# Another order for the first weights, the first convolution and the first windows of a three-layer kernel

### What is the reference?

```python
out = np.einsum('hk,bskhg->bshg', softmax(weight), x_unf)      # 7-tap convolution, per head
gate = 1.0 / (1.0 + np.exp(-(x @ w_gate)))                     # 192 -> 1536
x1 = (gate * (x @ w_val)) @ w_out1                             # 1536 -> 192
h = x1 @ w_in                                                  # 192 -> 2048
g = (a[0] + a[1]*h + a[2]*h**2 + a[3]*h**3) / (1 + |b0|*|h| + |b1|*h**2 + 1e-6)
out = g @ w_out2                                               # 2048 -> 192
```

### Which lines change?

It touches the order of the start only; the arithmetic is the same. Numbers like L414 in rows of the changed kernel are its own lines.

- Up weights are cut anew (`cuts`): gate and val into the first 384 columns (window 0's) and the other 1152, in into two of 1024. Out 1 gets the `seed` buffer, so that it needn't wait for a free one.
- SyncE loads gate 0, val 0, gate 1, then chunk 1's x, in and out 2; ScalarE's own DMA queue loads val 1 and out 1.
- Chunk 0's convolution runs over the tail block first (256 columns), then over the main blocks (512). ScalarE, not DMA, doubles chunk 0's tail (`double_first_tail`). VectorE, not GpSimd, makes chunk 0's main low part.
- The splits of the weight pieces are placed anew (`split_in`): val 1 and out 1 in window 1, in in window 3 of period 0, out 2 in window 0 of period 1.
- TensorE's order changes in period 0 and in window 0 of period 1 (`ramping`). There, ScalarE's `round_x0_main` and GpSimd's `split_x0_main` move ahead as well.
- `FRAC_RING = 2` becomes `HIGH_RING = 2` and `LOW_RING = 2`.

```diff
+        cuts = {"gate": (0, G_TILES * P, d_ff1), "val": (0, G_TILES * P, d_ff1), "in": (0, d_ff2 // 2, d_ff2)}
...
+        def ramping(i, w):
+            return isinstance(i, int) and WINDOWS * i + w < H_BEHIND
...
-            "gate": (denom, d_ff1), "val": (numer, d_ff1), "out1": (denom, tiles1 * d_model),
+            "gate": (denom, d_ff1), "val": (numer, d_ff1), "out1": (seed, tiles1 * d_model),
...
-        in_period0 = {1: ("out1",), 2: ("in",), 3: ("out2",)}
+        split_in = {(0, 1): [("val", 1), ("out1", 0)], (0, 3): [("in", 0), ("in", 1)], (1, 0): [("out2", 0)]}
...
+            load_piece(sp, "gate", 0)
+            load_piece(sp, "val", 0)
+            load_piece(sp, "gate", 1)
+            load_x(1)
+            sp.wait_ge(w_low_done, split_count("gate", 1))
+            load_piece(sp, "in", 0)
+            load_piece(sp, "in", 1)
+            sp.wait_ge(w_low_done, split_count("val", 1))
+            load_piece(sp, "out2", 0)
...
+                    if isinstance(i, int) and i == 0:
+                        up_gate(i, w, 0)
+                        up_gate(i, w, 1)
+                        up_gate(i, w, 2)
+                        up_val(i, w, 0)
+                        up_val(i, w, 1)
+                        up_val(i, w, 2)
+                        down_gated(*one, 0)
+                        down_gated(*one, 1)
+                        down_gated(*one, 2)
+                    elif ramping(i, w):
+                        up_gate(i, w, 0)
+                        up_gate(i, w, 1)
+                        up_gate(i, w, 2)
+                        up_val(i, w, 0)
+                        down_gated(*one, 0)
+                        down_gated(*one, 1)
+                        down_gated(*one, 2)
+                        up_val(i, w, 1)
+                        up_val(i, w, 2)
...
+            def double_first_tail():
+                act.wait_ge(conv0_tail_step, taps)
+                for copy in range(2):
+                    for half in range(2):
+                        nc.scalar.activation(tail_twice[copy * tail:(copy + 1) * tail, half * HALF:(half + 1) * HALF],
+                                             conv[half * tail:(half + 1) * tail, BLOCKS - 1],
+                                             ACT.Copy).then_inc(tail0_copied, 1)
+                act.wait_ge(tail0_copied, 4)
...
-            for name, n in first_pieces:
-                round_weights(name, n)
-            round_x0_main(0)
-            round_x0_tail(0)
-            for name, n in split_order[len(first_pieces):]:
-                if name in ("gate", "val"):
-                    round_weights(name, n)
+            round_weights("gate", 0)
+            load_piece(act, "val", 1)
+            load_piece(act, "out1", 0)
+            double_first_tail()
+            round_x0_tail(0)
+            round_weights("val", 0)
+            round_x0_main(0)
+            round_weights("gate", 1)
...
+                    if w == 0 and ramping(i, w) and is_chunk(i) and not (isinstance(i, int) and i == 0):
+                        round_x0_main(i)
                     round_gated(*one, 0)
...
+                    for name, n in pieces(i, w):
+                        if name != "out1":
+                            round_weights(name, n)
                     round_gated(*one, 1)
                     round_gated(*one, 2)
+                    if ("out1", 0) in pieces(i, w):
+                        round_weights("out1", 0)
```

More of the change, by code:

```diff
@@ L199, in build @@
         first_col = {"gate": 0, "val": d_ff1, "in": 2 * d_ff1}
-        split_order = [(name, n) for n in range(n_up1) for name in ("gate", "val")]
-        split_order += [("out1", 0)] + [("in", n) for n in range(n_up2)] + [("out2", 0)]
+        split_order = [("gate", 0), ("val", 0), ("gate", 1), ("val", 1), ("out1", 0), ("in", 0), ("in", 1), ("out2", 0)]
         def split_count(name, n):
@@ L208, in up_piece @@
             raw, cols = stage[name]
-            c = n * PIECE
-            return raw[:, c:c + PIECE], raw[0:tail, cols + c:cols + c + PIECE], first_col[name] + c
+            start, end = cuts[name][n:n + 2]
+            return (raw[:, start:end], raw[0:tail, cols + start:cols + end],
+                    slice(first_col[name] + start, first_col[name] + end))
         def down_piece(name):
@@ L215, in down_piece, with pieces, load_piece @@
             return dst, raw[:, 0:cols].rearrange("p (t n) -> p t n", t=tiles)
-        in_period0 = {1: ("out1",), 2: ("in",), 3: ("out2",)}
+        split_in = {(0, 1): [("val", 1), ("out1", 0)], (0, 3): [("in", 0), ("in", 1)], (1, 0): [("out2", 0)]}
+        def pieces(i, w):
+            return split_in.get((i, w), ()) if isinstance(i, int) else ()
+        def load_piece(eng, name, n):
+            src = {"gate": w_gate, "val": w_val, "in": w_in, "out1": w_out1, "out2": w_out2}[name]
+            if name in first_col:
+                main, tail_rows, _ = up_piece(name, n)
+                start, end = cuts[name][n:n + 2]
+                eng.dma_start(main, src[0:P, start:end]).then_inc(raw_in[name, n], 16)
+                eng.dma_start(tail_rows, src[P:d_model, start:end]).then_inc(raw_in[name, n], 16)
+            else:
+                eng.dma_start(down_piece(name)[1], src.rearrange("(t p) n -> p t n", p=P)).then_inc(raw_in[name, n], 16)
         @block.sync
@@ L525, in period @@
                     exp(*one, 0)
-                    if w == 0 and is_chunk(i) and not (isinstance(i, int) and i == 0):
+                    if w == 0 and not ramping(i, w) and is_chunk(i) and not (isinstance(i, int) and i == 0):
                         round_x0_main(i)
@@ L566, in period @@
                     one, two = before(i, w, 1), before(i, w, 2)
+                    if w == 0 and ramping(i, w) and is_chunk(i) and not (isinstance(i, int) and i == 0):
+                        split_x0_main(i)
                     low_fraction(*two, 0)
@@ L598, in conv_tap @@
                         dve.wait_ge(x_in, 16 * (chunk + 1))
-                        after(dve, x0_main_low, chunk)
-                        after(dve, tail_in, 64 * chunk)
+                        dve.wait_ge(x0_main_low, chunk)
+                        after(dve, tail_in, 64 * (chunk - 1))
+                        if isinstance(chunk, int) and chunk == 1:
+                            dve.wait_ge(tail0_copied, 4)
                         nc.vector.tensor_scalar(conv[:], shifted, tap_w[:, 0:1], None, ALU.mult).then_inc(conv_step, 1)
@@ L731, in period @@
                     gate(*one, 2)
+                    if w > 0:
+                        for name, n in pieces(i, w):
+                            split_weights(name, n)
                     if w == 1:
```

130 lines of the change are left out of this document (57 added, 73 removed).

### Where does the old version spend its time?

One profiled execution on the slowest core, in us unless ns is written; L12 is line 12 of the kernel. 1 busy time (PEld: TensorE's weight loads), 2 busy tenths in 40 slices (PEclk: granted clock), 3 DMA queues, 4 the chain that ended last, 5 costly groups with the idle time before them and its releaser, 6 DMA issues.

```text
span 1408.2 us, 16896 instructions
## 1 busy us (share of the span) xinstructions
PE 1293.7 (92%) x5440; PEld 1032.7 (73%) x5440; DVE 1252.8 (89%) x1198; ACT 1123.0 (80%) x1283; POOL 639.3 (45%) x340
## 2 busy tenths in 40 slices
PE   2789999999999999999999999999999999999673
PEld 1567777777777777777877777787777777787452
DVE  6647999999999999999999999999999999988896
ACT  4358988888888888888888888888888888988552
POOL 0333445445545553554455444545454454444333
PEclk9899999999999999999999999999999999999887
DMA  4200001010000001010000101000010100000000
GB/s 141 80 19 0 20 3 29 1 31 0 19 11 7 23 0 30 0 30 0 11 19 0 30 0 30 0 11 19 0 30 0 30 0 11 8 8 4 0 12 11
DMA packets 17176, 23.93 MB, mean 17 GB/s; under 512 B 2432, under 2 KB 10112, under 8 KB 17152
## 3 DMA queue, kind: packets, MB, share of 16 engines
q1 hardware_dynamic: 17152, 23.62, 6.1%
HBM read 13.13 MB, written 6.29 MB: 14 GB/s over the span
## 4 chain that ended last, share of the span: by engine, by line
PE 57%; DVE 18%; issue 9%; POOL 8%; ACT 5%; DMA 1%; DVEq 0%; POOLq 0%; SPq 0%; ACTq 0%
POOL frac_low L559 8%; PE up_ps L281 7%; PE up_ps L282 7%; PE up_ps L283 7%; PE up_ps L285 7%; PE up_ps L284 6%; PE acc_main L288 5%; DVE denom L710 5%; PE acc_main L289 5%; PE acc_tail L290 5%; PE acc_tail L292 5%; PE acc_main L291 5%; DVE denom L700 4%; DVE numer L681 2%; ACT seed L452 2%
## 5 line engine op out<-in xcount | busy, mean ns | idle before, releaser
L559 POOL TENSOR_TENSOR frac_low<-denom,seed 128x1024 fp32r<-128x1024 f32 x128 | 338.9, 2648 | 655.8 <-DVE denom L710 646.6
L550 POOL TENSOR_TENSOR gated_low<-gated,gated_high 128x512 fp32r<-128x512 f32 x192 | 282.1, 1493 | 75.3 <-ACT gated_high L441 75.3
L281 PE MATMUL up_ps<-x_high,up_high 128*128 128x512 f32 x640 | 256.4, 401 | 49.1 <-DVE denom L663 19.3
L282 PE MATMUL up_ps<-x_high,up_low 128*128 128x512 f32 x640 | 253.6, 396 | 0.0
L283 PE MATMUL up_ps<-x_low,up_high 128*128 128x512 f32 x640 | 253.3, 396 | 0.0
L284 PE MATMUL up_ps<-x_tail_high,up_tail 128*128 128x512 f32 x640 | 252.2, 394 | 0.0
L285 PE MATMUL up_ps<-x_tail_low,up_tail 128*128 128x512 f32 x640 | 252.2, 394 | 0.0
L452 ACT ACTIVATE seed<-up_ps,coef 128x1024 f32<-128x1024 f32 x128 | 143.1, 1118 | 110.4 <-PE up_ps L285 57.1
L673 DVE TENSOR_TENSOR numer<-up_ps,numer 128x1024 f32<-128x1024 f32 x128 | 156.4, 1222 | 61.0 <-ACT numer L461 40.9
L281 PEld LDWEIGHTS up_ps<-x_high,up_high 128*128 128x128 f32 x640 | 122.4, 191 | 85.0 <-issue 27.2
L710 DVE SCALAR_TENSOR_TENSOR denom<-numer,coef,denom 128x1024 f32<-128x1024 f32 x128 | 173.8, 1358 | 1.8
(11 more groups left out here) (71 smaller groups left out, 2303.4 us busy)
## 6 DMA issues: line engine op xcount, KB each, us to landing
x_raw<-x_chunks SPq DMA_DIRECT2D x16, 393.0 KB, 3.1
tail_twice<-conv SPq DMA_DIRECT2D x64, 64.0 KB, 2.0
out_chunks<-out_main SPq DMA_DIRECT2D x16, 256.0 KB, 2.0
out_chunks<-tail_part SPq DMA_DIRECT2D x16, 128.0 KB, 2.3
numer<-w_out SPq DMA_DIRECT2D x1, 1536.0 KB, 9.9
denom<-w_out SPq DMA_DIRECT2D x1, 1152.0 KB, 6.2
denom<-w_in SPq DMA_DIRECT2D x4, 256.0 KB, 3.8
denom<-w_gate SPq DMA_DIRECT2D x3, 256.0 KB, 3.4
```

The source lines that it names most:

```text
L281: nc.tensor.matmul(acc, up_high[:, cols], x["high"][:], start=True, stop=False)
L282: nc.tensor.matmul(acc, up_low[:, cols], x["high"][:], start=False, stop=False)
L550: nc.gpsimd.tensor_tensor(gated_low[:, b], gated[:, b], gated_high[:, b], ALU.subtract).then_inc(gated_low_done, 1)
L559: nc.gpsimd.tensor_tensor(ring(frac_low, j, 2, FRAC_RING), ring(denom, j), ring(seed, j), ALU.mult).then_inc(frac_low_done, 1)
```

### How long did it take before?

| | us |
|---|---|
| median of 3 runs | 1410.97 (1410.64 to 1411.8) |
| the profiled execution | 1410.03 |
| its span in the trace | 1408.2 |
| TensorE busy | 1293.7 |
| VectorE busy | 1252.8 |
| ScalarE busy | 1123.0 |
| GpSimd busy | 639.3 |

### What happened to the run time?

New time over old: 0.9882, so faster.

| | before | after |
|---|---|---|
| median of the runs, us | 1411.01 | 1394.56 (1393.71 to 1394.86, 4 runs) |
| the profiled execution, us | 1410.03 | 1394.61 |
| its span, us | 1408.2 | 1392.8 |

The ratio is 0.9882, 95% interval 0.9865 to 0.9899: 16.5 us less. The forecast was 1393 (1386 to 1400).

The account below looks back on a forecast made before the run. TensorE's latency-bound start was taken to set the gain: 16.6 + 47.6 + 1.9 + 6.0 + 1.5 + 0.5 = 74.1 us to first h matmul against 92.84; 18.0 less after 0.7 for clock, 1392.0, forecast 1393 (1386 to 1400).

Parts of the forecast that it names:

- a microsecond won before h is won at the end: Start, before the first h matmul at 92.84 us: time won there carries through, as the h windows after it have no reserve.
- First matmul: Start of chunk 0: convolution ends at 13.9, four VectorE steps follow, first matmul at 16.6 us, a gain of 0.9 us.
- Queues: Weight loads over two queues: DMA engines already full, all loads covered, so this part is worth nothing by itself.
- Windows 0 to 3: Period 0: windows of 10.2 us instead of 16.2, TensorE waiting 0.9, 0.3 and 0.2 us, window 3 ending at 57.5.
- The term on contention: Two-input steps of VectorE and GpSimd side by side: VectorE at 0.4 of its speed, GpSimd at 0.8.
- Rival (c): Start: gates moved ahead wait for banks as long as downs waited for `gated_low`; 1405 us, chance 4%.
- (a): VectorE paces windows 1 to 3, TensorE waiting 2 us more in each, 6 us in all; 1399 us, chance 20%.
- (b): Chunk 1's convolution ends 2 us earlier, so its tail's wait and low clock go, 3.8 us; 1389 us, chance 17%.
- (d): Steady part: the rhythm locks with VectorE and GpSimd overlapping more; at 2 us a chunk 1419 us, chance 3%.
- four splits of `in` from 45.5: Window 3, VectorE: with two convolution steps 7.0 us of work, ending at 54.4; TensorE newly waits 2.3 us for chunk 1's tail.
- Hand-over: Period 1, window 0, into h: two up tiles instead of four cover x1's 4.15 us, so some 2.0 us of wait appear.
- Clock: Low clock behind the 2.3 us wait costs 1.5 us; a second stretch before h 0 to 1.7, taken as 0.7.

Follow-up runs that it names:

- experiment 5: Changed kernel with chunk 1's last two convolution steps ahead of the splits of `in` on VectorE: 1388.73 us, ratio 0.9843.
- experiment 3: Changed kernel with val 1 and out 1 issued by SyncE behind gate 1, one queue for all loads: 1393.46 us, ratio 0.9879.
- experiment 7: Changed kernel with ScalarE's four roundings of `in` ahead of the first gated tile's rounding in window 3 of period 0: 1391.49 us, ratio 0.9867.
- experiment 4: Changed kernel with chunk 0's convolution in seven steps over all three blocks, the tail copied by ScalarE afterwards: 1395.11 us, ratio 0.9892.
- experiment 2: Kernel before the change with only TensorE's order of the first five windows changed: 1402.66 us, ratio 0.9941.
- experiment 6: On top of experiment 5, window 0 of period 1: out 2 rounded behind all three gated tiles, x1's main low part before its tail's: 1387.35 us.
- experiment 9: The changed kernel itself measured once more, nothing altered: 1394.95 us, ratio 0.9888.

### Why was the prediction right?

**Where the gain is made.** That a microsecond won before h is won at the end held to within one here, and to within 1.4 in experiment 5: 16.8 us at the first h matmul, 16.0 us at the stores, 16.5 in the medians; there 4.4 at h, 5.6 at the stores, 5.8 in the medians. The difference lies in the low clock in the h windows behind the waits of 3.53 and 2.64 us, which falls differently from run to run (experiments 3 and 7). Behind the first of these waits the changed kernel's profile has 14 starts 0.4 us or more apart, that of experiment 5 has 8.

**First matmul.** 15.81 against 16.6. A step over 256 columns took 0.52 us as counted (3.09 for six), one over 512 took 0.78; the first of each is a one-input step and takes less (0.35 and 0.48), which I counted as a full one. Experiment 4 leaves open what this part is worth.

**Queues.** Booked at nothing; experiment 3 confirms it. The rule cited from the Trainium skill (DMA: Bandwidth & Descriptors, Issuing engines are not separate DMA queues) agrees with these traces: from 6 to 8 and from 8 to 10 us the DMA share was 1.00 and 1.00 at 276 and 274 GB/s with two queues, and 1.08 and 1.09 at 316 and 265 GB/s with one (experiment 3), so the engines were full either way.

**Windows 0 to 3.** Nearly every time was met: val 1's low part done at 29.8 (29.9), out 1's at 33.5 (33.3), the convolution steps of window 1 at 37.6 (37.4), TensorE at window 2 at 37.2 (36.8), at window 3 at 47.7 (47.3), its end at 58.2 (57.5). The term on contention was sized right for these splits. VectorE:

```profile
27.48 2.34 DVE L667 TENSOR_TENSOR up_tail<-numer,up_tail 64x1152 fp32r<-64x1152 f32 x1
...
29.88 2.71 DVE L672 TENSOR_TENSOR down<-seed,down 128x1536 fp32r<-128x1536 f32 x1
```

Alone the first takes 1.36 us, and the second 1.76 us; the extra of 1.0 us is that of the earlier trace rows. Its mechanism was not what I counted, both engines slowed while both run. The split of out 2 tells the two apart. VectorE, GpSimd, VectorE, GpSimd:

```profile
63.80 2.29 DVE L672 TENSOR_TENSOR down<-numer,down 128x2048 fp32r<-128x2048 f32 x1 [2.06 <-ACT down L420]
...
64.36 2.88 POOL L595 TENSOR_TENSOR gated_low<-gated,gated_high 128x512 fp32r<-128x512 f32 x1 [4.61 <-ACT gated_high L483]
...
66.00 2.31 DVE L674 TENSOR_TENSOR down<-numer,down 128x1024 fp32r<-128x1024 f32 x1
...
67.20 2.27 POOL L595 TENSOR_TENSOR gated_low<-gated,gated_high 128x512 fp32r<-128x512 f32 x1
```

VectorE's step, there first, takes the 2.29 us that it took before, though GpSimd's runs beside it for 1.7 us. GpSimd's first step then ends 1.15 us after it (alone 1.30), VectorE's next 1.07 us after that (alone 1.22), and GpSimd's second 1.16 us later. The waiting lies inside the rows' durations. They ran one behind the other, each within 0.15 us of its time alone, and so did the steps from 27.30 to 32.59. The stricter rule of the Trainium skill (SBUF — State Buffer, Who interferes with whom) says this, that the shared port is held exclusively, and the trace agrees.

**Rival (c),** the new order waiting as long as the old, came true by half for the order alone (experiment 2: a gain of 8.4 us of 16.5). I argued against it from the gating's short way only; what keeps it away is that the change also clears the splits out of that way. Rivals (a), (b) and (d) didn't come; of (b) the opposite did, the convolution ended 2.1 us later than forecast and not 2 us earlier.

**Period 1, window 0: the term that was mis-sized.** The wait for chunk 1's tail was 3.61 us, forecast 2.3, because the convolution ended at 56.5 and not at 54.4. The step of mine that failed is "four splits of `in` from 45.5". ScalarE, VectorE, VectorE, ScalarE:

```profile
45.65 0.63 ACT L483 ACTIVATE gated_high<-gated 128x512 fp32r<-128x512 f32 x1 [1.54 <-PE acc_tail L303]
...
47.26 1.47 DVE L664 TENSOR_TENSOR up_low<-denom,up_high 128x1024 fp32r<-128x1024 f32 x1 [2.08 <-ACT up_high L414]
...
53.50 2.99 DVE L651 SCALAR_TENSOR_TENSOR conv<-x_raw,tap_w,conv 128x768 f32<-128x768 f32 x2
...
60.38 0.63 ACT L444 ACTIVATE x_tail_high<-tail_twice 128x512 fp32r<-128x512 f32 x1 [2.62 <-DMA tail_twice<-conv]
```

The rounding of the first gated tile, ahead of `in` on ScalarE, waited 1.54 us for a down tile. `round_gated` (L441 before) asks for the down tile three back, since `gated_high` has three places; in the old order that tile was long done, in the new one it stands behind six up tiles. I had followed the banks through the new order, and not this buffer. From the end of the convolution to TensorE it took 5.35 us, as forecast. Experiment 7 takes the wait and the rounding behind it out of the way of `in` and gets 3.5 us; experiment 5 goes round the whole chain and gets 5.8 us.

**A second miss that stayed hidden.** I let GpSimd deliver the last gated tile at about 65.8. It did at 69.47: 1.2 us because its two steps began later, and 2.5 us because they took 5.11 us beside the split of out 2 where I had counted 2.6. "In time" still held, by 1.0 us, only because TensorE itself was late and reached the third down tile at 70.43 instead of 66.6. In experiment 7, where it is there sooner, it waits 0.53 us for just this tile (68.10).

**Hand-over.** 1.53 us of wait before h and some 0.3 before val 2, forecast 2.0 and 0.3. Experiment 6 removes half of the first.

**Clock.** The stretch behind the 3.61 us cost 1.7 us (9 starts in 3.71 us, 61.84 to 65.55), forecast 1.5. The 0.7 us booked for a second stretch at h didn't come in this run: too much by that. Nor is the length of the wait enough to tell: the forecast leaned on a wait of 2.63 us with a low stretch behind it, and in the changed kernel the same wait (2.64 us, before 107.31) has full clock behind it. The errors are -0.8 us at the first matmul, +1.5 over the windows up to 58.2 (of which 0.7 is the low clock at the start, 2.6 us instead of 1.9, and in experiment 9 only 1.8), +1.3 for the tail's wait and about nothing behind it: the first h matmul came at 76.0 instead of 74.1. Without the 0.7 booked at h that is 1.2 us of gain less than forecast, and the h windows lost 0.8 more. With 0.6 from the drain the profiled execution took 1394.61, 2.6 us over the 1392.0 of the sum. That 1393 is nevertheless within 1.6 us of the median is in part luck: the 0.9 us added because the profile before lay below its median had no counterpart after, and the errors at the first matmul and at h, 1.5 us, have the opposite sign of the others.

### What carries over to other kernels?

Moving work ahead on one engine pays only as far as the producers of what it needs stand early on theirs: here neither half of the change alone gave what both gave together. When an instruction is moved back, look for every buffer that it frees, not only for what it produces, since a producer elsewhere may wait for that buffer and hold up what is queued behind it. And a wait newly made is worth looking at for what stands in front of its producer: two steps of 1 us, moved ahead of splits nobody wanted yet, gave another 5.8 us.

### What did the runs show of the hardware?

- In the four profiles with a wait of 3.6 us before chunk 1's first tile (the changed kernel twice, experiments 3 and 4), a stretch at a granted clock of 0.50, 1.2 instead of 2.4 GHz, followed for some 3 to 6 us. One wait of 2.08 us was followed by full clock (1.00, experiment 7).
- The length of the wait alone doesn't decide it. The wait of 3.5 us in the first h window was followed by low clock in the changed kernel (86.71) and by full clock in experiments 3 (88.82) and 7 (84.48). That of 2.64 us was followed by full clock in the changed kernel (107.31) and by low clock in experiment 3 (106.69), and a wait of 1.5 us before h by full clock in the changed kernel and by low clock in experiment 3.
- Low stretches in other places shift the same kernel's first h matmul by 0.4 us and its first store by 0.3 us (194.10 and 193.85, experiment 9). That a low clock at one wait stands in for one at the next fits the first stores of the changed kernel's two profiles and of experiments 3 and 4, all between 193.85 and 194.10 us though h began between 76.01 and 76.55. No run tests it by itself.
- VectorE's and GpSimd's steps with two inputs from SBUF ran one behind the other where they met: GpSimd's step took 2.88 instead of 1.30 us while VectorE's, there first, took its 2.29 us.
